# First gate products of a chunk: one wait for all split blocks of x, or one wait per block

**Profile.** The page is one execution under the profiler, slowest core; times in us unless marked ns, Lnnn a source line. Parts: engine busy times, 40 slices in busy tenths (PEclk is TensorE's granted clock), DMA queues, the critical chain, the costliest instruction groups (busy, mean ns, idle before and its releaser), DMA issues.

```text
span 960.3 us, 15231 instructions
## 1 busy us (share of the span) xinstructions
PE 907.2 (94%) x5584; PEld 749.3 (78%) x5584; DVE 408.5 (43%) x972; ACT 329.8 (34%) x740; POOL 183.5 (19%) x144
## 2 busy tenths in 40 slices
PE   5787789999999999999799999999999999999997
PEld 2555557777777777878699989989998998998997
DVE  5666776666766676354414422122112112112112
ACT  3455545545554555345524211121112112112111
POOL 4344322222222120125407410010001001001000
PEclk9889999999999999999999999999999999999999
DMA  5131111111111100400305000000000000000000
GB/s 155 49 127 41 51 40 38 31 33 38 38 38 38 38 26 14 132 1 1 99 1 165 0 33 1 1 18 15 0 0 33 0 0 33 0 0 33 0 0 33
DMA packets 36786, 33.51 MB, mean 35 GB/s; under 512 B 5776, under 2 KB 27280, under 8 KB 36752
## 3 DMA queue, kind: packets, MB, share of 16 engines
q1 hardware_dynamic: 36752, 33.06, 11.6%
HBM read 28.33 MB, written 4.72 MB: 34 GB/s over the span
## 4 chain that ended last, share of the span: by engine, by line
PE 87%; DVE 5%; issue 2%; POOL 2%; ACT 1%; DMA 1%; POOLq 0%; ACTq 0%; SPq 0%; DVEq 0%
PE m_bk L1066 8%; PE s_bk L1089 6%; PE tt_bk L1174 5%; PE s_bk L1176 5%; PE s_bk L1174 5%; PE s_bk L1175 5%; PE tt_bk L1176 5%; PE tt_bk L1175 5%; PE o_bk L1007 5%; PE tt_bk L999 4%; PE s_bk L953 4%; PE o_bk L1089 4%; PE m_bk L1191 3%; PE m_bk L1190 3%; PE m_bk L1189 3%; PE s_bk L1066 2%
## 5 line engine op out<-in xcount | busy, mean ns | idle before, releaser
L886 DVE TENSOR_TENSOR gv<-gv,s_bk 128x384 f32<-128x384 f32 x71 | 39.4, 554 | 289.4 <-PE s_bk L1176 289.4
L530 ACT ACTIVATE p_nat<-s_bk,negmax 128x512 f32<-128x512 f32 (+2 forms) x144 | 77.9, 548 | 94.9 <-DVE negmax L729 94.8
L597 ACT ACTIVATE gv<-tt_bk 128x384 f32<-128x384 f32 x70 | 34.5, 492 | 206.7 <-PE tt_bk L1176 206.7
L1174 PE MATMUL tt_bk<-x_hi,w_hi 128*128 128x384 f32 x280 | 94.7, 338 | 8.2 <-POOL x_lo L492 8.2
L1174 PE MATMUL s_bk<-x_hi,w_hi 128*128 128x384 f32 x288 | 96.3, 334 | 0.0
L1176 PE MATMUL s_bk<-x_hi,w_lo 128*128 128x384 f32 x288 | 96.2, 334 | 0.0
L1175 PE MATMUL s_bk<-x_lo,w_hi 128*128 128x384 f32 x288 | 96.2, 334 | 0.0
L1176 PE MATMUL tt_bk<-x_hi,w_lo 128*128 128x384 f32 x280 | 94.3, 337 | 0.0
L1175 PE MATMUL tt_bk<-x_lo,w_hi 128*128 128x384 f32 x280 | 94.0, 336 | 0.0
L604 ACT CAST gv_hi<-gv 128x384 fp32r<-128x384 f32 x72 | 36.9, 513 | 158.0 <-PE m_bk L1191 135.9
L729 DVE TENSOR_REDUCE negmax<-s_bk 128x1 f32<-128x512 f32 (+2 forms) x144 | 67.4, 515 | 51.0 <-PE s_bk L953 42.7
(11 more groups left out here) (144 smaller groups left out, 1846.6 us busy)
## 6 DMA issues: line engine op xcount, KB each, us to landing
qkT<-in_q SPq DMA_DIRECT2D x16, 288.0 KB, 2.8
qkT<-in_k SPq DMA_DIRECT2D x16, 288.0 KB, 2.8
out<-o_sb SPq DMA_DIRECT2D x18, 256.0 KB, 2.0
v_raw<-in_v SPq DMA_DIRECT2D x16, 256.0 KB, 2.7
w_raw<-in_moe_w_gate SPq DMA_DIRECT2D x12, 256.0 KB, 4.5
w_raw<-in_moe_w_val SPq DMA_DIRECT2D x12, 256.0 KB, 4.9
w_raw<-in_moe_w_out SPq DMA_DIRECT2D x12, 256.0 KB, 6.0
xT<-in_moe_w_in SPq DMA_DIRECT2D x1, 2048.0 KB, 8.5
```

What stands on the lines that cost most here:

```text
L530: nc.scalar.activation(dst, s_tile(tile), ACT.Exp, bias=negmax[:, n:n + 1], accum_out=den[:, n:n + 1]).then_inc(exp_ok, 1)
L1174: mm(o, w3_hi[f][:, a], x2_hi[:, d, :], start=d == 0, stop=False)
```

**Old kernel.**

- time, median of 3 runs: 964.6 us (963.66 to 966.36)
- profiled execution, time: 962.04 us
- its span: 960.3 us
- TensorE busy: 907.2 us (94%)
- VectorE busy: 408.5 us (43%)
- ScalarE busy: 329.8 us (34%)
- GpSimd busy: 183.5 us (19%)
- mean granted TensorE clock, as a share of full speed: 0.979
- chain of waits, share of TensorE: 87%

**Computes.**

```python
def _moe_ref(x, w_in, w_out, g_ln) -> np.ndarray:
    h = x @ w_in
    h_max = np.max(h, axis=-1, keepdims=True)
    e = np.exp(h - h_max)
    sm = e / (np.sum(e, axis=-1, keepdims=True) + 1e-09)
    solu = h * sm
    mu = np.mean(solu, axis=-1, keepdims=True)
    var = np.mean((solu - mu) ** 2, axis=-1, keepdims=True)
    ln = (solu - mu) / np.sqrt(var + 1e-06) * g_ln
    return (ln @ w_out).astype(np.float32)

def _moe2_ref(x, w_gate, w_val, w_out) -> np.ndarray:
    gate = 1.0 / (1.0 + np.exp(-(x @ w_gate)))
    val = x @ w_val
    return (gate * val @ w_out).astype(np.float32)
```

**Change tried.** For block f = 0 of a chunk, the wait for the count of the fourth split block of x is replaced by four waits, one ahead of the three gate products of each block d, for the count of that block. In tiles 12 to 15, ScalarE and GpSimd split the block of x in front of the weight block; before, it was behind it. No operation is added or removed but three waits per chunk.

```diff
@@ gpsimd (POOL), loop over the last tiles of the first layer
                 if i > T_END + 1:
+                    split_x2_block(0, i - T_END - 2)
                     split_w3(i - T_END - 2)
-                    split_x2_block(0, i - T_END - 2)
@@ scalar (ACT), the same loop
                 if 0 <= f < EARLY:
+                    split_x2_block(0, f)
                     split_w3(f)
-                    split_x2_block(0, f)
@@ tensor (PE), gate_val(c, f)
-                if f == 0:
-                    pe.wait_ge(x2_lo_ok, c * DC + DC)
                 k = n if isinstance(n, int) else f + HOISTED
                 for part, o, s in ((0, gate_bank(k), gate_ready), (1, val_bank(k), val_ready)):
...
                     for d in range(DC):
+                        if f == 0 and part == 0:
+                            pe.wait_ge(x2_lo_ok, c * DC + d + 1)
                         a = slice((part * DC + d) * P, (part * DC + d + 1) * P)
                         mm(o, w3_hi[f][:, a], x2_hi[:, d, :], start=d == 0, stop=False)
                         mm(o, w3_hi[f][:, a], x2_lo[:, d, :], start=False, stop=False)
```

**Predicted.** From the second layer's first chunk on, TensorE was taken to set the end, waiting for other engines only on the low half of split x. 7.8 + 5.2 + 2.1 = 15.1 us off 964.6 gave 949.5 us, range 947 to 955.

**Effect.** Faster: a run takes 1.7% less time than it did.

The kernel after the change takes 947.72 us (median of 6 runs, 946.95 to 950.08), the kernel before 964.3 us beside it; the ratio is 0.9828, with a 95% interval of 0.9811 to 0.9845. That is 16.6 us less (14.9 to 18.2 by the interval). In a second comparison on another occasion the same pair gave 949.58 and 964.04 us, a ratio of 0.9851 (0.9837 to 0.9865), 14.5 us less.

The account below looks back on a forecast made before the run.

Parts of the forecast that it names:

- The chunks 1 to 5: At the starts of chunks 1 to 5, nine products move ahead of the last subtraction: 1.6 us less five times, 7.8 us.
- The idle time of the first chunk: At the first chunk's start, the fourth block of x is ready before its turn, so TensorE's 5.2 us wait goes.
- The slow products: The first chunk's first 24 products after the wait go from 6.4 us to the ordinary 4.27: 2.1 us less.
- The strongest case against: In TensorE's stream, three extra waits break load/product overlap and its next waits eat the gain: 966 us; chance of slower 0.02.
- The sum: Over the second layer's chunks: 7.8 + 5.2 + 2.1 = 15.1 us off 964.6.

**Why the prediction was right: TensorE's two waits, and the slow products behind one of them.**

The forecast was 949.5 us (947 to 955), as a sum of 15.1 us less; the kernel took 947.7 us against 964.3. The main cause of the gain is that TensorE, which sets the end in this part, no longer stands still for the low half of x. From the transposes of the first layer's last tile but one, just ahead of the first gate products, to the end of the program it is 472.5 us and not 488.1: 15.6 us less.

**The chunks 1 to 5.** The forecast was that nine of twelve gate products move in front of the last of four subtractions, 1.6 us five times, 7.8 us (which is nine products at 0.173 us, 1.56, five times). The trace has 8.1 us: a whole chunk, from one chunk's subtractions to the next's, takes 75.57 us and not 77.17, 6.4 us over four, and from the last chunk's subtractions to the end it is 82.8 us and not 84.5. With the four waits alone, and the splits in their old order, a chunk took 75.59 us. The fourth block was forecast to be met about when it lands. TensorE still lost some 0.3 us on it per chunk, which vanished when the products that read only the high part came first (75.28 us). So TensorE's loss per chunk before was 1.9 us (77.17 less 75.28), more than the 1.6 us that the profile shows as waiting. What goes of it is the time of the nine products, as forecast: from the landing of the fourth block to the end of the 24 products it was 4.40 us before (571.03 to 575.43) and is 2.79 us after (564.77 to 567.56). That this 1.6 us equals the waiting that the profile shows is chance.

**The idle time of the first chunk.** The forecast was that all of the 5.2 us go, since the fourth block would be ready before its turn. They went, since the fourth block's subtraction ended at 475.71 us and its products started at 476.40: from the transposes to the first gate product it was 6.75 us before and 1.32 us after, 5.4 us less. The 0.2 us above the forecast is in the row itself: the idle time is counted from the modelled end of the last transpose, and after the change the first gate product starts 0.25 us before that end (474.73 us, where the transposes end at 474.98). With the order of the splits alone, and one wait for all four blocks, 0.9 us of waiting stayed, and the part of the program behind the transposes was 6.4 us shorter; with the four waits alone, 3.5 us of waiting stayed there.

**The slow products.** The forecast was 2.1 us for the 24 products behind the idle time, 6.4 us down to the ordinary pace of 4.27. They took 6.38 us before and 4.27 after. That this was the price of idling and nothing else stood in the forecast without a reason. It was shown by filling the idle time of the kernel before with 28 useless products: the wait stayed, the granted clock stayed at 1.00 where it had been 0.50, the 24 products took 4.30 us, and the kernel ran in 961.99 us against 964.04. In the kernel after the change the granted clock is 1.00 there too. The Trainium skill, "TensorE: Matmul & The Clock Gate", section "What's actually happening", has the low clock as the default that activity releases; the trace agrees, 0.50 behind the empty stretch and 1.00 behind the filled one.

**The strongest case against.** It was that waits in the middle of TensorE's stream break the overlap of weight load and product, or that the next wait takes up the gain. Neither came. With 264 more satisfied waits than the change has, the same part took 472.46 us against 472.49. Behind the transposes only two waits of TensorE for another engine are left, both at weight loads: that for the fourth block (1.7 us in 5 places), and one for VectorE's low part of the output products' operand (1.5 us in 6 places), which was there before with 1.6 us.

**The sum.** 8.1 + 5.4 + 2.1 = 15.6 us by the traces, 15.1 by the forecast: the mechanism was right in each term, and two terms were 0.3 and 0.2 us short. The measured 16.6 us and, in a second comparison of the same two kernels, 14.5 us lie on both sides of it, and the intervals of both hold it. A difference of this size needs no further cause in the second layer: between the two traces of the changed kernel the start of the program differs by 1.5 us, and the rest by under 0.1.

**What to carry to other kernels.**

Where one engine's stream waits for a set of pieces that another produces one by one, a wait per piece lets it work while the rest is made, and satisfied waits cost TensorE nothing that could be seen here (264 of them, under 0.1 us). First ask which producer's other work stands in front of the piece: moving a 3.4 us split behind a 1.0 us one was worth 6.4 us alone, 2.1 of them in products that were no longer slow. Count an idle time of TensorE together with the pace of what follows it, and compare traces from a fixed place behind the variable start, which resolved 0.1 us where the measured times resolved about 1.5 either way.

**What was not expected of the hardware.**

**TensorE's clock can fall after work has begun again.** With the four waits alone, TensorE was idle for 3.54 us up to 479.86 us. The windows of that kernel:

```profile
478.00:479.00 1.00, 0.00 (x0) 0.00 (x0) 0.14 (x1) 0.01 (x1) 1.00 (x2) 1.00 0.00 0
479.00:480.00 1.00, 0.14 (x1) 0.15 (x2) 0.00 (x0) 0.00 (x0) 0.80 (x1) 1.00 0.00 0
...
480.50:481.00 0.50, 0.50 (x4) 0.50 (x3) 0.00 (x0) 0.32 (x1) 0.00 (x0) 0.89 0.00 0
481.00:481.50 0.50, 0.50 (x4) 0.50 (x3) 0.00 (x0) 0.17 (x1) 0.00 (x0) 0.50 0.00 0
```

The granted clock was 1.00 during the whole idle time and in the first products, and fell to 0.50 about 1 us after they had started; it was back at 1.00 at about 484.3 us. In the kernel before it fell while TensorE was still idle, at about 476.7 us, 3 us into the idle time:

```profile
476.50:477.00 0.50, 0.00 (x0) 0.00 (x0) 0.50 (x2) 0.50 (x1) 0.50 (x1) 0.74 0.06 20
477.00:477.50 0.50, 0.00 (x0) 0.00 (x0) 0.15 (x1) 0.02 (x1) 0.50 (x1) 0.50 0.00 0
```

The five idle times of 1.6 us at the later chunks left the pace as it was (4.27 us for 24 products).

**A VectorE operation took longer with GpSimd beside it.** The normalization `u_even<-u_even,st` of 128x1024 takes 0.81 us in the kernel before. With x split first, a subtraction on GpSimd begins just ahead of it, and it takes 1.43 us; in the timeline after:

```profile
474.83 1.43 DVE L821 TENSOR_SCALAR u_even<-u_even,st 128x1024 f32<-128x1024 f32 x1
```

The subtraction had started at 474.69 and ended at 475.71 us, so the normalization ended 0.55 us after it; with the order of the splits alone the distance was again 0.55 us (477.09 to 477.64). With the waits alone it stayed at 0.81. The Trainium skill, "SBUF — State Buffer", section "SBUF: two separate sides", has VectorE and GpSimd share one pair of ports as an exclusive lock: when a VectorE operation in a mode that uses both ports (or one with two SBUF inputs) meets one of GpSimd, the one that comes second blocks. The trace fits that but doesn't show it: had the whole normalization waited for the end of the subtraction, it would have ended 0.81 us behind it and not 0.55, the mode that it ran in isn't on record, and no run here took the subtraction away. It cost the kernel nothing, since TensorE transposes the result only from 484.6 us on; where it is needed at once, the new order would cost some 0.6 us a tile (an estimate from 1.43 less 0.81).

**The start of the program varies.** The transposes from which the traces are compared stood between 472.18 and 476.00 us in the eight profiled executions of seven kernels, which don't differ ahead of the first layer's tail. Nearly all of the difference (3.7 of 3.8 us) arises in the first 150 us: GpSimd's eighth scaling of q started at 146.24 us in the earliest and 149.98 us in the latest of them, and from there on each step took 25.45 us in both. What varies there was not looked into.
